# Sums of a normalization as single matmuls with ones, and the inverse root spread over the partitions through memory

## What was changed

- M waits for the sums of all three windows and is one matmul over 288 columns in place of three over 96.
- V has ones as weights and the squares as moving operand: one matmul over 288 columns, which leaves each sum on all 128 partitions. VectorE multiplies 96 partitions of it by the identity and reduces, which puts 3 sums on each of 96 partitions, and makes var_e as before.
- Step R, its diagonal on GpSimd, its matmul and its copy on ScalarE are gone. The root (96 x 3) is stored to memory one slot after V, and read back to all 128 partitions nine slots after V, into rs_b.
- Two steps of the coarse attention move by a slot (4 to 5, 6 to 7). A token order goes with the store: place y, window a is element 3y + a of the 288.

```diff
-    LATER = [(2, "Sd", 0), (4, "Sd", 1),
-             (6, "PdT", 0), (8, "S", 0), ...
+    LATER = [(2, "Sd", 0), (5, "Sd", 1),
+             (7, "PdT", 0), (8, "S", 0), ...
-    OWN = [(0, "V", 0), (7, "R", 0)]
-    OWN_FIRST = [(2, "V", 0), (9, "R", 0)]
+    OWN = [(0, "V", 0)]
+    OWN_FIRST = [(2, "V", 0)]
+    ROOT_OUT, ROOT_IN = 1, 9
...
+            def store_rstd(u):
+                sp.wait_ge(rstd_made, u + 1)
+                sp.dma_start(od_scr[u, 0:N].rearrange("(y a) -> y a", a=NW_U), rstd[0:W]).then_inc(rs_stored, 16)
+
+            def load_rstd(u):
+                sp.wait_ge(rs_stored, 16 * (u + 1))
+                if u >= 1:
+                    sp.wait_ge(y_used, KT * u)
+                sp.dma_start(rs_b[:], od_scr[u:u + 1, 0:N].to_broadcast([P, N])).then_inc(rs_in, 16)
...
             def rstd_of(u):
                 pool.wait_ge(var_made, u + 1)
-                chain(nc.gpsimd.tensor_tensor(rstd[0:W], var_e[0:W], neg_half[0:W], ALU.pow))
                 if u >= 1:
-                    pool.wait_ge(rs_done, u)
-                nc.gpsimd.tensor_tensor(diag[0:W], ident[0:W, 0:W].unsqueeze(1).to_broadcast([W, NW_U, W]),
-                                        rstd[0:W].unsqueeze(2).to_broadcast([W, NW_U, W]), ALU.mult).then_inc(diag_made, 1)
+                    pool.wait_ge(rs_stored, 16 * u)
+                nc.gpsimd.tensor_tensor(rstd[0:W], var_e[0:W], neg_half[0:W], ALU.pow).then_inc(rstd_made, 1)
...
             def mean(u):
                 i = place_of["M", u, 0]
+                pe.wait_ge(x_summed, NW_U * (u + 1))
                 wait_bank_out(pe, i)
-                for n in range(NW_U):
-                    at = slice(n * W, (n + 1) * W)
-                    pe.wait_ge(x_summed, NW_U * u + n + 1)
-                    ins = mm(pairs[pair_at(i)][:, 0, at], ones[:], xs[:, 0, at], start=True, stop=True, skip_group_check=True)
-                ins.then_inc(mean_done, 1)
+                mm(pairs[pair_at(i)][:, 0, 0:N], ones[:], xs[:, 0], start=True, stop=True).then_inc(mean_done, 1)

             def variance(u):
                 i = place_of["V", u, 0]
                 pe.wait_ge(sq_summed, u + 1)
                 wait_bank_out(pe, i)
-                for j in range(NW_U):
-                    ins = mm(pairs[pair_at(i)][0:W, 0, 2 * j:2 * j + 2], xs[:, 0, j * W:(j + 1) * W], ones[:, 0:2],
-                             start=True, stop=True, skip_group_check=True)
-                ins.then_inc(var_done, 1)
-
-            def spread(u):
-                ...
-                mm(pairs[pair_at(i)][:, 0, 0:N], ones[0:W, :], diag[0:W].rearrange("p a b -> p (a b)"), start=True,
-                   stop=True).then_inc(rs_done, 1)
+                mm(pairs[pair_at(i)][:, 0, 0:N], ones[:], xs[:, 0], start=True, stop=True).then_inc(var_done, 1)
...
             def var_of(u):
                 i = place_of["V", u, 0]
                 dve.wait_ge(var_done, u + 1)
+                src = pairs[pair_at(i)][0:W, 0, 0:N].rearrange("p (y a) -> p a y", a=NW_U)
+                chain(nc.vector.tensor_tensor(diag[0:W], src, ident[0:W, 0:W].unsqueeze(1).to_broadcast([W, NW_U, W]), ALU.mult))
                 if u >= 1:
-                    dve.wait_ge(diag_made, u)
-                src = pairs[pair_at(i)][0:W, 0, 0:2 * NW_U].rearrange("p (j o) -> p j o", o=2)[:, :, 0]
-                nc.vector.tensor_scalar(var_e[0:W], src, 1.0 / E, EPS_LN, ALU.mult, ALU.add).then_inc(var_made, 1)
+                    dve.wait_ge(rstd_made, u)
+                chain(nc.vector.tensor_reduce(var_e[0:W], diag[0:W], AX_X, ALU.add))
+                nc.vector.tensor_scalar(var_e[0:W], var_e[0:W], 1.0 / E, EPS_LN, ALU.mult, ALU.add).then_inc(var_made, 1)
```

More of the change, by code:

```diff
@@ L73, in fused_kernel @@
     LEAD = 24
-    LATER = [(2, "Sd", 0), (4, "Sd", 1),
-             (6, "PdT", 0), (8, "S", 0), (10, "PdT", 1), (12, "S", 2), (13, "OD", 0),
+    LATER = [(2, "Sd", 0), (5, "Sd", 1),
+             (7, "PdT", 0), (8, "S", 0), (10, "PdT", 1), (12, "S", 2), (13, "OD", 0),
              (14, "PT", 0), (16, "AV", 0), (17, "PT", 1), (19, "PT", 2), (21, "AV", 1), (24, "M", 0)]
@@ L145, in fused_kernel @@
                 ("PT", 0): [("pt_out", 0, 0)], ("PT", 1): [("pt_out", 1, 0)], ("PT", 2): [("pt_out", 2, 0)],
-                ("M", 0): [("hi_x", 0, 0), ("square", 0, 1)], ("R", 0): [("rs_out", 0, 0)]}
+                ("M", 0): [("hi_x", 0, 0), ("square", 0, 1)]}
     POOL_WORK = {("Sd", 0): [("norm_d", 0, 2)], ("Sd", 1): [("norm_d", 1, 2)],
@@ L331, in fused_kernel @@
         var_made = sem("var_made")
-        diag_made = sem("diag_made")
-        rs_done = sem("rs_done")
-        rs_made = sem("rs_made")
+        rstd_made = sem("rstd_made")
+        rs_stored = sem("rs_stored")
+        rs_in = sem("rs_in")
         w_hi_done = sem("w_hi_done")
@@ L412, in wait_step_out @@
                 eng.wait_ge(centred, 2 * u + 2)
-            elif kind == "V":
+            else:
                 eng.wait_ge(var_made, u + 1)
-            else:
-                eng.wait_ge(rs_made, u + 1)
         def last_on(pair):
@@ L623, in _ @@
                             load_window(NW_U * u + part + 2)
+                for kind, u, _ in steps_at(slot - ROOT_OUT):
+                    if kind == "V":
+                        store_rstd(u)
                 if slot >= SLOTS and slot % SLOTS == 1:
                     store_x2(slot // SLOTS - 1)
+                for kind, u, _ in steps_at(slot - ROOT_IN):
+                    if kind == "V":
+                        load_rstd(u)
                 if slot == SLOTS * (NU - 1) + 2:
@@ L905, in variance @@
                 wait_bank_out(pe, i)
-                for j in range(NW_U):
-                    ins = mm(pairs[pair_at(i)][0:W, 0, 2 * j:2 * j + 2], xs[:, 0, j * W:(j + 1) * W], ones[:, 0:2],
-                             start=True, stop=True, skip_group_check=True)
-                ins.then_inc(var_done, 1)
-            def spread(u):
-                i = place_of["R", u, 0]
-                pe.wait_ge(diag_made, u + 1)
-                wait_bank_out(pe, i)
-                mm(pairs[pair_at(i)][:, 0, 0:N], ones[0:W, :], diag[0:W].rearrange("p a b -> p (a b)"), start=True,
-                   stop=True).then_inc(rs_done, 1)
+                mm(pairs[pair_at(i)][:, 0, 0:N], ones[:], xs[:, 0], start=True, stop=True).then_inc(var_done, 1)
             def attend(slot):
@@ L933, in attend @@
                         mean(u)
-                    elif kind == "V":
+                    else:
                         variance(u)
-                    else:
-                        spread(u)
             prods = ((0, 0), (0, 1), (1, 0))
@@ L981, in gates @@
                     pe.wait_ge(w_split, lo_index["wr", 0, KT - 1] + 1)
-                    pe.wait_ge(rs_made, NU)
+                    pe.wait_ge(var_made, NU)
                 xx, ws = (mix_hi[c % 2][1], mix_lo[c % 2][1]), (wr_hi, wr_lo)
@@ L1157, in square @@
                     nc.scalar.activation(xc[:, half], xc[:, half], ACT.Square).then_inc(squared, 1)
[L1159 to L1164, removed]
             def hi_weight(*x):
@@ L1201, in attend @@
                         hi_x(u)
-                    elif what == "square":
+                    else:
                         square(u)
-                    else:
-                        rs_o(u)
             def prev_part(c, w):
@@ L1469, in scale_y @@
                 dve.wait_ge(h_used, NF1 * (u + 1))
-                dve.wait_ge(rs_made, u + 1)
+                dve.wait_ge(rs_in, 16 * (u + 1))
                 for d in ds:
```

## What the kernel has to compute

```python
# stage 1: attention on (4, 8, 576, 64), at full and at quarter resolution, added
x = attn_out.transpose(0, 2, 1, 3).reshape(4, 576, 512)
# stage 2
mu = np.mean(x, axis=-1, keepdims=True)
var = np.mean((x - mu) ** 2, axis=-1, keepdims=True)
xn = (x - mu) / np.sqrt(var + 1e-06) * g_ln
x = x + np.maximum(xn @ w_ch1, 0.0) @ w_ch2          # 512 -> 2048 -> 512
# stage 3: a gated layer with the token before mixed in
k = np.maximum(xk @ w_k, 0.0)                        # 512 -> 1024
out = 1 / (1 + np.exp(-(xr @ w_r))) * ((k * k) @ w_v)
```

## The kernel as it stood

| | before |
|---|---|
| median of 3 executions | 785.42 us (784.12 to 786.32) |
| profiled execution, its own time / its span | 784.24 us / 782.1 us |
| TensorE (PE) busy | 761.7 us, 97% |
| VectorE (DVE) / ScalarE (ACT) / GpSimd (POOL) busy | 422.9 / 273.5 / 230.6 us |
| granted TensorE clock | 0.999 of full speed |
| share of TensorE in the chain that ended last | 90% |
| longest wait of TensorE in the stage of 8 units | 2.8 us, once, for xc_lo of unit 0 |
| waits of TensorE before the matmuls of step M / V / R, whole run | 0.3 us / 0 / 0 |

### Profiler output for the unedited kernel

One profiled execution on the slowest core, in us unless ns is written; L12 is line 12 of the kernel. 1 busy time (PEld: TensorE's weight loads), 2 busy tenths in 40 slices (PEclk: granted clock), 3 DMA queues, 4 the chain that ended last, 5 costly groups with the idle time before them and its releaser, 6 DMA issues.

```text
span 782.1 us, 15869 instructions
## 1 busy us (share of the span) xinstructions
PE 761.7 (97%) x6492; PEld 701.8 (90%) x6492; DVE 422.9 (54%) x781; ACT 273.5 (35%) x648; POOL 230.6 (29%) x268
## 2 busy tenths in 40 slices
PE   5799999999999999999999999999999999999998
PEld 4699999999999999999999999998888888888886
DVE  5867654434643344553443432476687576766655
ACT  5665432223223223223223221455433434423322
POOL 5167654133343124344313313003111111111101
PEclk9999999999999999999999999999999999999999
DMA  9981450220440021251010001730103002010010
GB/s 186 242 270 38 98 100 9 49 56 9 83 93 31 13 55 47 45 96 50 9 30 31 2 13 35 266 108 33 53 0 109 1 4 78 1 54 1 1 54 27
DMA packets 115912, 48.49 MB, mean 62 GB/s; under 512 B 95616, under 2 KB 104832, under 8 KB 115840
## 3 DMA queue, kind: packets, MB, share of 16 engines
q1 hardware_dynamic: 115840, 47.49, 23.7%
HBM read 38.03 MB, written 9.44 MB: 61 GB/s over the span
## 4 chain that ended last, share of the span: by engine, by line
PE 90%; SPq 2%; DVE 2%; ACT 1%; issue 1%; POOL 1%; DMA 1%; POOLq 0%; DVEq 0%
PE psH L956 25%; PE psY L973 24%; PE psH L1007 12%; PE psY L1026 12%; PE psA L989 6%; SPq L533 2%; PE psA L858 2%; PE psA L889 2%; PE psA L806 1%; PE psA L834 1%; PE psA L819 1%; PE psA L869 1%; PE psA L915 1%; DMA v_win<-in_v_dram 1%; PE psA L899 0%
## 5 line engine op out<-in xcount | busy, mean ns | idle before, releaser
L1572 DVE SCALAR_TENSOR_TENSOR h_lo<-psH,h_hi 128x288 fp32r<-128x288 f32 x128 | 58.4, 456 | 222.8 <-ACT h_hi L1283 222.8
L956 PE MATMUL psH<-xc_hi,w_hi 128*128 128x288 f32 x512 | 156.6, 306 | 2.8 <-DVE xc_lo L1447 2.8
L973 PE MATMUL psY<-h_hi,w_hi 128*128 128x288 f32 x512 | 157.6, 308 | 0.0
L956 PE MATMUL psH<-xc_lo,w_hi 128*128 128x288 f32 x512 | 152.3, 297 | 0.0
L956 PE MATMUL psH<-xc_hi,w_lo 128*128 128x288 f32 x512 | 151.9, 297 | 0.0
L973 PE MATMUL psY<-h_hi,w_lo 128*128 128x288 f32 x512 | 150.8, 294 | 0.0
L973 PE MATMUL psY<-h_lo,w_hi 128*128 128x288 f32 x512 | 150.7, 294 | 0.0
L1283 ACT ACTIVATE h_hi<-psH 128x288 fp32r<-128x288 f32 x128 | 52.5, 410 | 241.5 <-PE psH L956 241.5
L780 POOL TENSOR_TENSOR relu_k<-relu_k 128x512 f32<-128x512 f32 (+1 forms) x40 | 39.0, 974 | 247.5 <-ACT relu_k L1246 247.5
L956 PEld LDWEIGHTS psH<-xc_hi,w_hi 128*128 128x128 f32 x512 | 97.1, 190 | 4.4 <-issue 3.0
L973 PEld LDWEIGHTS psY<-h_hi,w_hi 128*128 128x128 f32 x512 | 96.1, 188 | 4.1 <-issue 2.5
(11 more groups left out here) (171 smaller groups left out, 1349.0 us busy)
## 6 DMA issues: line engine op xcount, KB each, us to landing
w_raw<-in_moe_w_ch_dram SPq DMA_DIRECT2D x8, 1024.0 KB, 7.6
v_win<-in_v_dram SPq DMA_DIRECT2D x84, 56.0 KB
x_scratch<-x SPq DMA_DIRECT2D x8, 576.0 KB, 3.7
out_dram<-gate SPq DMA_DIRECT2D x18, 256.0 KB, 2.2
raw<-in_q_dram SPq DMA_DIRECT2D x112, 36.0 KB, 2.0
raw<-in_k_dram SPq DMA_DIRECT2D x96, 36.0 KB, 1.9
v_raw<-in_v_dram SPq DMA_DIRECT2D x12, 288.0 KB
x_sh<-x_scratch SPq DMA_DIRECT2D x3, 1026.0 KB, 6.6
```

Of the source, the lines that this page charges most:

```text
L956: ins = mm(psH[:, m % 2, 0:N], ws[a][:, kt, f * P:(f + 1) * P], xx[bb][:, kt], start=(kt == 0 and i == 0), stop=(kt == KT - 1 and i == 2))
L973: ins = mm(psY[:, d, 0:N], ws[a][:, f, d * P:(d + 1) * P], hs[bb][:, m % 2], start=(f == 0 and i == 0), stop=(f == NF1 - 1 and i == 2))
L1572: nc.vector.scalar_tensor_tensor(out=h_lo[:, m % 2], in0=psH[:, m % 2, 0:N], scalar=0.0, in1=h_hi[:, m % 2].bitcast(F32), op0=ALU.max, op1 ...
```

## Forecast, written ahead of the run

TensorE was taken to bound the stage of units: 5.8 us spared, less 0.3 us at the head and 0.3 us of small stalls, 785.4 - 5.2 = 780.2 us. It said 780.4 us, 8 times in 10 between 777.8 and 783.6.

## Measured

Change in run time: -0.28%.

| | before | after |
|---|---|---|
| median, 11 executions each | 785.40 us (784.1 to 788.04) | 782.88 us (782.36 to 785.0) |
| ratio after / before, 95% interval | | 0.9972 [0.9962, 0.9983] |
| profiled execution / its span | 784.24 / 782.1 us | 782.57 / 780.7 us |
| TensorE busy | 761.7 us | 755.7 us |
| VectorE / ScalarE / GpSimd busy | 422.9 / 273.5 / 230.6 us | 433.0 / 269.5 / 225.2 us |

What follows compares the result with a forecast made beforehand.

Steps and rivals of the forecast that it cites:

- within 0.3%: Whole kernel: the outcome that its time changes by no more than 0.3% either way; chance 0.15.
- TensorE bounds the stage of units: Stage of units: TensorE is 97% busy with 90% of the chain of waits, so work it drops shortens the run.
- The saving: TensorE, normalization: V, R and M cost 1.71 us a unit, afterwards 0.98 us; 0.73 us spared, 5.8 us over 8 units.
- A loss of 0.3 us at the head: Head's path: M of unit 0 cannot run its first two windows while the third is summed; costs some 0.3 us.
- VectorE's variance would be ready before the scaling of psY: VectorE: two new operations of about 0.45 us each end near 231.4, before its scaling of psY begins.
- the root on GpSimd would push its additions by 0.4 us: GpSimd: root and four additions some 0.4 us later; psY's last bank still free about 0.3 us before the next down.
- case for a slower kernel: VectorE's chain 1 us longer holds 7 first downs 0.9 us each, near 786; with coarse stalls about 788; chance 0.05.
- The transfers of the root are off the path: Store and load of the root: nine slots and then most of a unit to spare, tens of us.
- Small stalls elsewhere: Unspecified places in the kernel: small stalls put at 0.3 us in all.

## Review

### Why the prediction was right in direction and half off in size

The forecast was 780.4 us, the kernel takes 782.9 us; before it took 785.4 us. The main cause: TensorE got its 6.0 us back from the normalization and lost 5.3 us at the transposes of the coarse attention, because a step that was moved by one slot put ScalarE's exponentials behind a relu that was not ready. By the ratio of 0.9972 the gain falls into the outcome "within 0.3%", which was given a chance of 0.15; the time lies inside the range of 777.8 to 783.6 us. The prices of all steps leave 0.7 us of gain, the spans of the two traces differ by 1.4 us and the medians by 2.5 us; what more the medians gain than the spans, the traces do not show.

- TensorE bounds the stage of units, so matmuls taken away come off the end. Right: TensorE stays 97% busy, and with the exponentials moved ahead of that relu the kernel took 778.9 us, less than the forecast.
- The saving: 0.73 us a unit, 5.8 us in all, by taking a single matmul with ones at the price of the old spreading matmul, 0.49 us. Right: the prices of mean, variance and spreading fell from 13.3 to 7.3 us, 6.0 us, and both single matmuls cost 0.49 us. In part the sum comes out by luck: it counts eight means where seven lie among the large matmuls (5.7 us by its own prices), and the variance and the spreading of the first unit cost 0.66 and 0.81 us before, more than the prices taken.
- A loss of 0.3 us at the head, where the first mean can no longer begin with its first windows. Right, and a little less: from the last values step of the head to the first large matmul it takes 6.32 us where it took 6.11 us, 0.2 us more. It is hidden in the totals, where that matmul starts 0.4 us earlier, since what stands ahead of it in the head was 0.6 us shorter.
- VectorE's variance would be ready before the scaling of psY, the root on GpSimd would push its additions by 0.4 us, and the next unit's first down would still find its bank free. Right for the kernel as changed, with the push half of that: in one unit the scaling starts 0.1 us after the variance is done, the additions start 3.06 us after the variance matmul where they started 2.86 us after it, the last bank is free 0.6 us before its matmuls, and TensorE's idle time before the downs of all units is 0.1 us in all. What it did not see is that the same push reaches the coarse attention: with both coarse steps put back the kernel took 780.4 us, and there the root and the additions stood in the chain that ended last. Its case for a slower kernel is also summed too high: 1 us more on VectorE, less the 0.3 us to spare that it takes itself, is 0.7 us a unit and not 0.9; it did not come to that.
- The transfers of the root are off the path. Right as far as a trace can show: in one unit the root is stored at 231.33 us and read back at 235.02 us (6.8 us after the variance matmul; the nine slots are a place in SyncE's program and not a time), landings take 2.4 and 4.6 us (medians), and the copy is used at the next unit's start, over 50 us later.
- "Small stalls elsewhere", put at 0.3 us, with the two coarse-attention steps that move by one slot named only as something that would have to stall for the kernel to be slower. **This is the step that failed.** The main cause of the measured outcome is here: of the 6.0 us that the normalization spares TensorE, 5.3 us went into the coarse transposes, whose price rose from 0.55 us to 1.15 us in six units and to 2.27 us in one. At the odd slot the exponentials of the coarse scores stand in ScalarE's program behind the relu of the next block, and that relu waits for 12 matmuls. With only the exponentials moved ahead of that relu, and nothing else, the changed kernel went from 782.9 to 778.9 us, and TensorE's waits there from 4.2 to 0.2 us. The distance in slots between scores and transposes stayed at two, and the prediction follows nothing of what lies between them on ScalarE. It also names no wait for the value windows, where TensorE waits 0.8 us more.
- The move was not idle. With both steps put back the kernel took 780.4 us, and the second part of the scores then waited 1.6 us for the exponentials of the first. So the move saves about 2 us of scores and, with the exponentials one slot behind their scores, pays 5.3 us for it.

In the trace of the changed kernel ScalarE stood idle for 3.63 us before a relu at 240.16 us, and the exponentials behind it, whose bias was ready by 239.8 us, started at 240.47 us. The Trainium skill, page "TensorE: Matmul & The Clock Gate", section "Architectural detail: the array is 16× 32×32, not 1× 128×128", says that ScalarE and VectorE take their work strictly first in, first out. By that rule ready exponentials cannot pass a relu that waits, and the trace agrees.

### What to carry to other kernels

In a schedule of slots, the distance in slots between two steps of the bounding engine says little: walk the chain between them through every engine in program order, and see which item stands ahead of each link and what that item waits for. When steps go and others are moved in the same change, price each step from starts in the two traces, whole run, and the loss stands beside the gain. When a wait shows after a step was moved, try the order in the queue of the engine waited for before moving the step back: here the order gave 4.0 us, moving both steps back 2.5 us.

### What was not expected of the hardware

- In these rows short matmuls are priced by their number more than by their columns. V was six instructions of 2 columns and cost 0.53 us; it is two of 288 columns now and costs 0.49 us. M was six of 96 columns at 0.67 us, and is two of 288 at 0.49 us.
- A float32 matmul of 288 columns costs 0.49 us, one of the split products of 288 columns 0.133 us: a factor of 3.7. The Trainium skill, page "FP8 and Floating Point Precision", section "TensorE Precision Notes", gives true FP32 four passes through the array; by that it would be four times 0.133, 0.53 us (an estimate), and the trace is close to it, in two instructions.
- A step's own price does not depend on whether it stands before an up or before a down: the coarse scores cost 0.84 us at slots 2 and 5 alike, the transposes 0.55 us at 6, 7 and 10, where no wait is in the price.
- The first large matmuls of the units start 0.24 us apart and later ones 0.13, in all five traces, with 15 to 22 of the wide distances (22 before, 17 after). In one of the traces the granted clock is 0.50 from 38 to 42 us, the lower of the two levels (1.2 GHz); in the others the profile gives 1.00 there, though the starts are as far apart. At 0.11 us each this alone sets two profiled executions apart by up to 0.7 us.
